# Two experts' weights converted beside the expert slots, and a staggered first load of K and Q

**Profiler page.** How to read it: one execution, slowest core, us unless ns; L and a number is a source line. 1 busy time by engine, 2 the same in 40 slices (tenths; PEclk the granted TensorE clock), 3 DMA queues, 4 the chain that set the end, 5 groups by cost and what they waited for, 6 DMA issues and landing times.

```text
span 1070.9 us, 33266 instructions
## 1 busy us (share of the span) xinstructions
PE 911.5 (85%) x14555; PEld 650.3 (61%) x14555; DVE 490.3 (46%) x1022; ACT 319.6 (30%) x560; POOL 62.4 (6%) x78
## 2 busy tenths in 40 slices
PE   4277778777777639999999999699999999999998
PEld 4176667666666628777777788344645546465564
DVE  3997777777774161222222222366243351623400
ACT  1213232233333212322332222355243241513300
POOL 1000000000000011101110100410000100000000
PEclk9976555566566559999999999899999999999999
DMA  9858878686759655878886570310010100000000
GB/s 211 207 160 228 250 204 250 179 251 179 224 169 282 197 185 192 318 288 289 315 310 202 207 251 24 96 30 1 19 41 8 52 1 23 8 16 15 8 23 30
DMA packets 121808, 159.17 MB, mean 149 GB/s; under 512 B 36976, under 2 KB 96368, under 8 KB 121280
## 3 DMA queue, kind: packets, MB, share of 16 engines
q1 hardware_dynamic: 86560, 129.12, 38.5%
q10 hardware_dynamic: 31584, 17.11, 5.9%
q0 software_dynamic: 3520, 10.82, 3.6%
HBM read 163.49 MB, written 40.70 MB: 191 GB/s over the span
## 4 chain that ended last, share of the span: by engine, by line
PE 71%; DVE 9%; DMA 8%; issue 7%; SPq 3%; ACT 2%; ACTq 0%; POOL 0%; DVEq 0%
PE bank L537 18%; PE s_bank L552 12%; PE s_bank L506 10%; PE bank L495 7%; PE bank L552 6%; DMA W<-w_parts 4%; PE bank L373 3%; PE bank L361 2%; PE s_bank L395 2%; PE bank L429 2%; PE bank L406 2%; PE bank L410 2%; PE bank L384 2%; DVE prod L799 2%; DVE T_inst L802 2%
## 5 line engine op out<-in xcount | busy, mean ns | idle before, releaser
L537 PE MATMUL bank<-xT,WI 128*128 128x512 f16 x864 | 189.8, 381 | 1.1 <-DVE xT L1006 1.1
L537 PEld LDWEIGHTS bank<-xT,WI 128*128 128x128 f16 x864 | 83.7, 98 | 104.7 <-DVE g L1015 4.6
L506 PE MATMUL s_bank<-W,hT 128*128 128x384 f16 x744 | 126.0, 326 | 10.3 <-DVE hT L989 8.6
L495 PE MATMUL bank<-xsT,W 128*128 128x128 f16 x2232 | 131.3, 220 | 2.6 <-issue 2.2
L495 PEld LDWEIGHTS bank<-xsT,W 128*128 128x128 f16 x2232 | 128.5, 99 | 3.8 <-issue 2.6
L552 PE MATMUL s_bank<-WO,gT 128*128 128x384 f16 x768 | 126.9, 326 | 0.0
L506 PEld LDWEIGHTS s_bank<-W,hT 128*128 128x128 f16 x744 | 71.1, 98 | 56.2 <-issue 8.9
L552 PEld LDWEIGHTS s_bank<-WO,gT 128*128 128x128 f16 x768 | 75.1, 98 | 49.0
L1017 DVE TENSOR_TENSOR gT<-g,gT 128x512 f16<-128x512 f32 x96 | 66.4, 692 | 65.7 <-ACT gT L717 65.7
L717 ACT CAST gT<-g 128x512 f16<-128x512 f32 x96 | 59.3, 618 | 83.2 <-DVE g L1015 83.2
L1015 DVE TENSOR_TENSOR g<-bank,sig 128x512 f32<-128x512 f32 x96 | 65.6, 683 | 32.6 <-ACT sig L713 32.6
(11 more groups left out here) (134 smaller groups left out, 869.2 us busy)
## 6 DMA issues: line engine op xcount, KB each, us to landing
W<-w_parts SPq DMA_DIRECT2D x248, 384.0 KB
stage<-in_w SPq DMA_DIRECT2D x128, 192.0 KB, 3.8
w_parts<-parts SPq DMA_DIRECT2D x128, 192.0 KB, 3.5
KQ<-in_kq SPq DMA_DIRECT2D x48, 192.0 KB, 5.6
KV<-in_kv SPq DMA_DIRECT2D x24, 384.0 KB, 6.0
y_sorted<-ys ACTq DMA_DIRECT2D x31, 192.0 KB, 4.4
x_rows<-Y_sb ACTq DMA_DIRECT2D x96, 48.0 KB, 3.6
x_homes<-x_rows SPq DMA_DIRECT2D x24, 192.0 KB, 4.5
```

The source lines that it names most:

```text
L495: m = pe.matmul(b[:, f_ * P:(f_ + 1) * P], w1h(j % NW, pw)[:, kd, fi * P:(fi + 1) * P], xsT[:, j % 2, px, kd * P:(kd + 1) * P], start=(kd ...
L506: m = pe.matmul(b[:, 0:DM], hT[:, j % 2, ph, fi * P:(fi + 1) * P], w2h(j % NW, pw)[:, fi, :], start=(fi == 0 and t == 0), stop=(fi == KF - ...
L537: m = pe.matmul(bank[2 + t % 3][:], wi(pw)[:, kd, fi * P:(fi + 1) * P], xT[:, n % 2, px, kd], start=(kd == 0 and i == 0), stop=(kd == KD - ...
```

**Starting point.**

- time, median of 3 (lowest to highest): 1073.87 us (1073.62 to 1076.58)
- profiled execution: its time, its span: 1072.64 us, 1070.9 us
- first residual of the recurrence, last one: 52.9 us, 356.1 us
- TensorE, VectorE, ScalarE busy: 911.5, 490.3, 319.6 us
- 104 to 168 us: TensorE, VectorE busy; granted clock; DMA share: 49.87, 48.29 us; 0.55; 0.82
- 168 to 232 us: TensorE, VectorE busy; granted clock; DMA share: 49.00, 47.94 us; 0.60; 0.83
- 424 to 488 us (slots): TensorE busy; granted clock; DMA share: 57.65 us; 1.00; 0.77
- 488 to 552 us (slots): TensorE busy; granted clock; DMA share: 61.75 us; 1.00; 0.87
- issues `stage<-in_w` and `w_parts<-parts`: 128 of 192 KB each way
- issues `x_rows<-Y_sb`: 96 of 48 KB, 3.6 us to landing

**Computes.**

```python
# delta-rule attention: 4 x 8 heads, 768 steps, head size 48
for t in range(S):
    y[:, :, t] = einsum('bhd,bhde->bhe', q[:, :, t], state)
    v_old = einsum('bhde,bhd->bhe', state, k_n[:, :, t])
    state += bt * einsum('bhd,bhe->bhde', k_n[:, :, t], v[:, :, t] - v_old)
x = y.transpose(0, 2, 1, 3).reshape(3072, 384)
# top-1 mixture of 8 experts, 384 -> 1024 -> 384
idx = argmax(x @ w_gate); gate = softmax(x @ w_gate)[idx]
x = gate * (relu(x @ w1[idx]) @ w2[idx])
# dense layer, 384 -> 2048 -> 384
h = x @ w_in
out = (h * sigmoid(h)) @ w_out
```

**Modification.** Weight pieces of experts 6 and 7 (eight pieces) leave the attention stage, which now takes one piece a chunk. ScalarE loads three of them when the attention has ended, splits two before the first slot and one in each of slots 0 to 5, with VectorE's half behind it; the pieces of the dense layer start six slots later, and the weight load of a slot waits for the late stores of the experts that it can need. An expert without tokens now gets a slot (`thr` of 0 becomes -1). The gate's value is computed behind the token list instead of ahead of the counts. SyncE asks for K and Q of the first four chunks and beta, and for the rest when the fourth gram is done. The heads are laid out so that a row of x is stored in packets of two heads (96 numbers) instead of one.

```diff
+    EA = 6
+    NP = 4 * EA
+    NL = 4 * (E - EA)
+    LB = 3
...
-            cut.append(cut[-1] + (2 if c >= NC - IB or c in range(IB, NC - IB, IB) else 1))
+            cut.append(min(cut[-1] + 1, NP))
...
+        LATE_FIRST, LATE = 2, NL - 2
+        late_in = lambda j: range(LATE_FIRST + j, min(LATE_FIRST + j + 1, NL))
+        late_of = lambda j, b: len(range(b, 4 * max(min(j, E - 1) + 1 - EA, 0), LB))
...
-        x_v = x_dram.rearrange("(s b) m -> s (b m)", b=B).rearrange("s (g j d) -> j s g d", j=HQ, d=D)
+        x_v = x_dram.rearrange("(s b) (j e) -> j s b e", b=B, j=HQ)
...
             sp.dma_start(b_inst[:], beta_inst).then_inc(beta_load, 16)
+            sp.wait_ge(gram_mm, IB)
             for c in range(IB, LEAD):
                 load_kq(c)
...
             def load_weights(j, layer):
+                for b in range(LB if layer == 0 else 0):
+                    if late_of(j, b):
+                        sp.wait_ge(late_store[b], 16 * late_of(j, b))
...
+            def load_late(i):
+                if i >= LB:
+                    act.wait_ge(late_lo, i - LB + 1)
+                e_, layer, begin = w_piece(NP + i)
+                act.dma_start(l_stage[:, i % LB], (w1, w2)[layer][e_, :, begin:begin + PC]).then_inc(late_load[i % LB], 16)
+            def split_late(i):
+                act.wait_ge(late_load[i % LB], 16 * (i // LB + 1))
+                if i >= LB:
+                    act.wait_ge(late_store[i % LB], 16 * (i // LB))
+                act.mul(l_parts[:, i % LB, 0], l_stage[:, i % LB], SW).then_inc(late_hi, 1)
+            def store_late(i):
+                act.wait_ge(late_lo, i + 1)
+                e_, layer, begin = w_piece(NP + i)
+                act.dma_start(w16_v[e_, layer][:, :, begin:begin + PC], l_parts[:, i % LB]).then_inc(late_store[i % LB], 16)
+                if i + LB < NL:
+                    load_late(i + LB)
...
-            load_piece(0)
+            for i in range(LB):
+                load_late(i)
             act.wait_ge(rt_dve, 4)
             act.activation(expd[:], shifted[:], ACT.Exp).then_inc(exp_done, 1)
+            for i in range(LATE_FIRST):
+                split_late(i)
+            for i in range(LATE_FIRST):
+                store_late(i)
...
+                    if h == 0:
+                        for i in late_in(j - 1) if j else ():
+                            store_late(i)
                     act.activation(hT[:, j % 2, 0, h * 512:(h + 1) * 512], bank[2 + h + 2 * (j % 2)][:], ACT.Relu).then_inc(h_hi, 1)
+                for i in late_in(j):
+                    split_late(i)
                 act.wait_ge(l2_mm, j + 1)
...
-                if j % 3 == 2 and j // 3 < NFP:
-                    split_piece(j // 3)
+                if j >= LATE and (j - LATE) % 3 == 2 and (j - LATE) // 3 < NFP:
+                    split_piece((j - LATE) // 3)
...
-            dve.wait_ge(exp_done, 1)
-            dve.tensor_reduce(gate[:], expd[:], AX_X, ALU.add).then_inc(rt_dve, 1)
...
+            dve.wait_ge(exp_done, 1)
+            dve.tensor_reduce(gate[:], expd[:], AX_X, ALU.add).then_inc(gate_step, 1)
```

More of the change, by code:

```diff
@@ L43, in build @@
     HPC = PC // 2
-    NP = 4 * E
+    EA = 6
+    NP = 4 * EA
+    NL = 4 * (E - EA)
+    LB = 3
     NST = 4
@@ L141, in build @@
             f_stage = sbm("f_stage", [P, PW])
+            l_stage = sbm("l_stage", [P, LB, PC])
+            l_parts = sbm("l_parts", [P, LB, 2, PC], F16)
         xg = sb("xg", [P, 2, BT, DM])
@@ L183, in build @@
         halved = sem("halved")
+        thr_made = sem("thr_made")
         l_copied, slots_ready = sem("l_copied"), sem("slots_ready")
+        gate_step = sem("gate_step")
         gate_ready, pos_ready, token_ready = sem("gate_ready"), sem("pos_ready"), sem("token_ready")
@@ L191, in build @@
         f_hi, f_lo = sem("f_hi"), sem("f_lo")
+        late_load, late_store = sems("late_load", LB), sems("late_store", LB)
+        late_hi, late_lo = sem("late_hi"), sem("late_lo")
         xg_first = sems("xg_first", BT)
@@ L464, in _ @@
             pe.matmul(bank[1][:, 0:NT * E], ones16[:], flat, start=True, stop=True).then_inc(rt_pe, 1)
-            pe.wait_ge(rt_dve, 33)
+            pe.wait_ge(rt_dve, 31)
             for i in range(NT):
@@ L599, in store_y @@
                 for j in range(HQ):
-                    act.dma_start(x_v[j, c * C:(c + 1) * C], Y_sb[rows(j), c % 2]).then_inc(x_store[c % 2], 16)
+                    act.dma_start(x_v[j, c * C:(c + 1) * C], Y_sb[rows(j), c % 2].rearrange("t (b g) d -> t b (g d)", b=B)).then_inc(x_store[c % 2], 16)
             def convert(i, h):
@@ L693, in _ @@
                 act.dma_start(ys_dram[j * P:(j + 1) * P], ys[:, j % 2]).then_inc(ys_store[j % 2], 16)
-                if j % 3 == 2 and j // 3 < NFP:
-                    split_piece(j // 3)
-                if j % 3 == 0 and 0 < j // 3 < NFP:
-                    load_piece(j // 3)
+                if j >= LATE and (j - LATE) % 3 == 2 and (j - LATE) // 3 < NFP:
+                    split_piece((j - LATE) // 3)
+                if j >= LATE and (j - LATE) % 3 == 0 and (j - LATE) // 3 < NFP:
+                    load_piece((j - LATE) // 3)
             def cast_x(n, kd):
@@ L895, in _ @@
             dve.tensor_scalar(rev[:], iota[:, 0:E], -1.0, float(E), ALU.mult, ALU.add).then_inc(rt_dve, 1)
-            dve.tensor_scalar(thr[:], iota[:, 0:NT], float(P), None, ALU.mult).then_inc(rt_dve, 1)
+            dve.tensor_scalar(thr[:], iota[:, 0:NT], float(P), None, ALU.mult).then_inc(thr_made, 1)
+            dve.wait_ge(thr_made, 1)
+            dve.memset(thr[:, 0:1], -1.0).then_inc(rt_dve, 1)
             dve.wait_ge(logits_mm, NT)
@@ L909, in _ @@
             dve.tensor_tensor(onehot[:], first[:], wide(pos[:], TE, 2), ALU.is_equal).then_inc(rt_dve, 1)
-            dve.wait_ge(exp_done, 1)
-            dve.tensor_reduce(gate[:], expd[:], AX_X, ALU.add).then_inc(rt_dve, 1)
[L912 to L915, removed]
             dve.wait_ge(rt_pe, 2)
             dve.tensor_copy(tot[:], bank[1][:, 0:NT * E].rearrange("p (n e) -> p e n", n=NT)).then_inc(rt_dve, 1)
-            dve.wait_ge(rt_dve, 10)
+            dve.wait_ge(rt_dve, 8)
@@ L919, in _ @@
             dve.wait_ge(rt_pool, 2)
             dve.tensor_tensor_scan(fl(inc), fl(keep), fl(tot), 0.0, ALU.mult, ALU.add).then_inc(rt_dve, 1)
-            dve.wait_ge(rt_dve, 11)
+            dve.wait_ge(rt_dve, 9)
             dve.tensor_tensor(before[:].rearrange("p n e -> p e n"), inc[:], tot[:], ALU.subtract).then_inc(rt_dve, 1)
             dve.tensor_tensor(cmp[:], inc[:, :, NT - 1:NT].to_broadcast(ET), wide(thr[:], ET, 1), ALU.is_gt).then_inc(rt_dve, 1)
+            dve.wait_ge(rt_dve, 11)
@@ L924, in _ @@
+            dve.tensor_reduce(slots_of[:], cmp[:], AX_X, ALU.add).then_inc(rt_dve, 1)
+            dve.wait_ge(rt_dve, 12)
+            dve.tensor_tensor_scan(slot_end[:], ones[:, 0:E], slots_of[:], 0.0, ALU.mult, ALU.add).then_inc(rt_dve, 1)
             dve.wait_ge(rt_dve, 13)
-            dve.tensor_reduce(slots_of[:], cmp[:], AX_X, ALU.add).then_inc(rt_dve, 1)
-            dve.wait_ge(rt_dve, 14)
-            dve.tensor_tensor_scan(slot_end[:], ones[:, 0:E], slots_of[:], 0.0, ALU.mult, ALU.add).then_inc(rt_dve, 1)
@@ L928, in _ @@
-            dve.wait_ge(rt_dve, 15)
             dve.tensor_tensor(slot_start[:], slot_end[:], slots_of[:], ALU.subtract).then_inc(rt_dve, 1)
             dve.tensor_tensor(cmp2[:], wide(jota, SE, 2), wide(slot_end[:], SE, 1), ALU.is_ge).then_inc(rt_dve, 1)
+            dve.wait_ge(rt_dve, 15)
+            dve.tensor_reduce(slot_e[:], cmp2[:], AX_X, ALU.add).then_inc(rt_dve, 1)
+            dve.wait_ge(rt_dve, 16)
+            dve.tensor_scalar(slot_e[:], slot_e[:], float(E - 1), None, ALU.min).then_inc(rt_dve, 1)
@@ L931, in _ @@
             dve.wait_ge(rt_dve, 17)
[L932 to L935, removed]
             dve.tensor_copy(slot_ei[:], slot_e[:])
@@ L938, in _ @@
             dve.tensor_tensor(before[:], before[:], bank[0][:, 0:NT * E].rearrange("p (n e) -> p n e", n=NT), ALU.add).then_inc(rt_dve, 1)
-            dve.wait_ge(rt_dve, 20)
+            dve.wait_ge(rt_dve, 18)
             dve.scalar_tensor_tensor(out=before[:], in0=wide(slot_start[:], TE, 1), scalar=float(P), in1=before[:],
                                      op0=ALU.mult, op1=ALU.add).then_inc(rt_dve, 1)
+            dve.wait_ge(rt_dve, 19)
+            dve.tensor_tensor(before[:], before[:], onehot[:], ALU.mult).then_inc(rt_dve, 1)
+            dve.wait_ge(rt_dve, 20)
+            dve.tensor_reduce(pos[:], before[:], AX_X, ALU.add).then_inc(rt_dve, 1)
             dve.wait_ge(rt_dve, 21)
[L943 to L946, removed]
             dve.tensor_copy(pos_i[:], pos[:]).then_inc(pos_ready, 1)
             dve.tensor_scalar(at_row[:], pos[:], 1.0 / P, -(P - 1) / (2 * P), ALU.mult, ALU.add).then_inc(rt_dve, 1)
-            dve.wait_ge(rt_dve, 24)
+            dve.wait_ge(rt_dve, 22)
```

(30 more changed lines are left out.)

**After the run.** The edit cost 0.99% of the run time.

The changed kernel took 1084.28 us (median of 4, 1082.65 to 1088.86), against 1073.74 us (median of 4) for the kernel before on the same chip: ratio 1.0099, 95% interval 1.0068 to 1.0131. It is 1% slower, 10.5 us. The profiled execution, 1088.86 us with a span of 1087.1 us, is the longest of the four, so its trace shows 4.6 us more than the median.

The account below looks back on a forecast made before the run. The prediction took TensorE to set the pace in the attention stage, with 60 us of issue gaps behind data traffic. It summed 17 + 3 + 1 + 1 - 4 = 18 us gained: 1056 us, range 1040 to 1070.

Parts of the forecast that it names:

- the loss in the slots: Slots 0 to 6: late stores and loads compete with weight loads of first slots and first expert change; 4 us lost, at most 10.
- The gain in the attention: Attention stage: fewer weight pieces and x-store packets shorten TensorE's 60 us of issue gaps by about 17 us, ends 5 and 28.
- the share of the gaps that goes with the traffic: Attention stage: a quarter to a third of TensorE's 60 us of issue gaps was estimated to go.
- The small terms: Outside the main attention gain: 3 us at the start, 0.9 us from the gate, 1 us from the last x store.
- The start: Fourth gram: asking later for K and Q of the next four chunks should save 3 us of a 4.85 us gap.
- The end of the attention and the routing: Last x store, 4.90 us, may save 1 us; the gate's operations leave the routing chain, 0.9 us in all.
- The other side: Slower ending, about 1078 us: issue gaps are fixed fetch latency and late pieces hold first weight loads 10 us; chance 0.07.

**Why the prediction was wrong.**

The forecast was 18 us faster (1056 us, range 1040 to 1070); the kernel became 10.5 us slower, 1084.28 against 1073.74 us.

**The main cause is a wait that the change puts into SyncE's queue.** The load of a slot's weights now waits for the late stores of every expert that the slot could have, by its number: slot 7 waits for all eight pieces, although it holds expert 2 in this run and expert 6 begins at slot 21. The last piece is split in slot 5 and its store is issued in slot 6, at 453.92 us. SyncE stood 12.4 us at this wait and began slot 7's loads at 459.48 us; before, slot 7 began with no gap. TensorE stood 9.80 us, and then ran the first layer in 6.45 instead of 4.18 us. With this wait alone moved to slots 16 and 17 the gap was gone and the ratio to the kernel before fell from 1.0099 to 1.0028, 7.6 us of the 10.5. The prediction put the loss in the slots at 4 us, at most 10, and looked only at shared bandwidth in the first slots and at the first change of expert; it did not ask at which slot the new wait is met and when the last store of that wait can end. Both numbers stood in the code: stores end in slot 6, the wait is in slot 7's load, which had been issued a whole slot ahead.

**The slots' loss was mis-sized beyond that wait too.** The slots grew from 271.4 to 294.8 us, 23.4 us for the 4 forecast. With the wait moved they still took 283.5 us. With the wait moved and the late loads and stores cut to an eighth of their width, the waits for weights in slots 1 to 8 fell from 9.8 to 2.2 us and the ratio fell from 1.0028 to 0.9967: the late pieces' traffic beside the weight loads costs 6.5 us, with a wide interval, some 2 to 11 us. The profile says why. In the first 70 us from the start of slot 0 the DMA share was 0.79 before, 0.93 with the late pieces and the wait moved (346 GB/s), 0.77 with the narrow ones. So there was room on the mean, but not where the expert changes: from 463 to 472 us, while the weights of expert 2 came in, the kernel before already had a DMA share of 1.03 (405 GB/s), and the second layer of slot 8 waited 0.26 us for them. "DMA: Bandwidth & Descriptors" in the Trainium skill, section "Queues, rings and completion order", says that each DMA engine serves its queues in turn, a packet at a time, so that a late store of ScalarE's queue takes its share from SyncE's weight loads; the waits that come and go with the traffic fit this, but no run here shows the turn-taking itself.

**The gain in the attention was forecast at 17 us and is about half of that.** TensorE has some 60 us of idle time there that the profile puts down to no wait ("issue"). The prediction read it as instructions that arrive late behind data, and let a quarter to a third of it go with a quarter of the weight pieces. The profiles, by the number of pieces in the attention, from the first residual to the last:

| pieces, profiles | recurrence | issue gaps | TensorE busy | granted clock | DMA share |
|---|---|---|---|---|---|
| 32, two | 303.2, 303.5 us | 64.1, 60.4 us | 227.6, 227.1 us | 0.61, 0.62 | 0.77, 0.76 |
| 24, four | 291.6 to 300.2 us | 57.1 to 63.9 us | 218.7 to 223.0 us | 0.62 to 0.64 | 0.65 to 0.66 |
| 4, one | 267.5 us | 45.8 us | 213.4 us | 0.66 | 0.35 |

Eight pieces less bring about 8 us on average. Only some 3 us of that are gaps; 7 us are TensorE's busy time, which the prediction did not count. The step that failed is the share of the gaps that goes with the traffic: even with 28 pieces less, some three quarters of them stayed.

That the gaps are late instructions is borne out by the traces. Counted through TensorE's matmuls and weight loads, all 302 issue gaps of the recurrence in the seven profiles stand at the same place of a block of 256 instructions. Exactly one 16 KB packet of the instruction queue (queue 8 of the profile, 114 such packets for TensorE's 29,353 instructions) landed between one such place and the next, and TensorE went on 0.8 to 1.8 us after it had landed. But the data traffic lengthens this delivery only a little. At the median, in the kernel before and where a gap followed, the packet started 1.9 us after the block before had begun, took 1.0 us, and TensorE went on 1.4 us later; with only four pieces these were 1.4, 1.0 and 1.4 us. So going from a DMA share of 0.77 to one of 0.35 took half a microsecond of over four off each of these blocks. Why the rest takes as long as it does stays open, and so does why the busy time fell.

**The small terms held, roughly.** The start was to save 3 us: the first residual came 5.4 us earlier, but ScalarE then waited 12.79 us for its third weight piece, which came at 48.73 us, no earlier than before (48.47 us), and its first copy of the recurrence came at 52.20 instead of 55.07 us, 2.9 us earlier. The end of the attention and the routing were to save 2 us: from the last residual to the last step of the token list took 36.2 instead of 37.9 us. With the late pieces taken back and everything else kept the kernel took 1069.31 us, ratio 0.9974 (0.9941 to 1.0008), which fits these few microseconds but does not prove them.

**The other side was named with the wrong place.** The prediction gave 0.07 to a slower ending and about 1078 us on two conditions: gaps that are a fixed fetch latency and do not shrink, and late pieces that hold up the first weight loads by 10 us. The first came true for the most part; the hold of 10 us did too, but at slot 7, through a wait rather than through shared bandwidth at the first slots. It should have had more than 0.07.

Of the 10.5 us, then: 7.6 us are the wait and 6.5 us the traffic, against some 3 us from the other parts (three ratios, each against the kernel before on the same chip). What is left is under 1 us, and by the profiles two things cancel in it: the recurrence is about 8 us shorter, and the slots, without the wait and with narrow late loads, are still 7.2 us longer than before. ScalarE's place for the late DMA issues is not seen as a cause: behind the ReLUs instead of ahead, the time was 1073.51 instead of 1074.8 us, and the waits only moved to the next weight load.

**What to carry to other kernels.**

When work moves to a later stage, find the first instruction that waits for its end, and compare that place with the slot in which the work ends: a wait by the worst case, in a queue that carries the loads of everything behind it, is paid by everyone, whatever the data. Before work goes into a stage because its engines are idle there, look at the transfers at the stage's worst moment and not at the mean: here the loads at a change of expert had just fitted. And idle time without a releaser is no budget until it is known what makes it up: here a count of the instructions between the gaps, in the trace of the kernel before alone, would have shown the blocks of 256, and a run with much less of the supposed cause showed how much of them goes with it.

**What the runs showed of the hardware.**

A wait in SyncE's queue does not appear in TensorE's waits: the profile of TensorE called the 9.80 us "issue", because the load that it waited for had not been issued. The queue's own waits name it. After that pause the granted clock was 0.60 from 470 to 476 us, mostly the lower of the two levels (1.2 of 2.4 GHz), and 72 matmuls took 6.45 instead of 4.18 us. In these traces a gap of 10 us so cost 11 to 12 us. Short pauses went either way: after 1.88 us for weights a layer still ran in 4.07 us, and after the same 2.03 us for VectorE one ran in 4.06 us and another in 5.74 us.

In streams of small matmuls TensorE stopped between blocks of 256 instructions, at 41 to 45 of 67 such places in the recurrence, for 45.8 to 64.1 us in all, each time until shortly after a 16 KB instruction packet had landed.

With 4 instead of 32 weight pieces in the attention the granted clock of the recurrence was 0.66 instead of 0.61 and TensorE was busy 14 us less with the same matmuls; four profiles with 24 pieces lie between (0.62 to 0.64). Which of traffic, gaps and clock moved the others is not shown.
